# Attention and two MLPs on one core: order of small copies around the low-rank mix, at the first scores and at the first Strassen product

## What was changed

- First cluster rows: the last 256 columns of the k rows are turned into a free stretch of PSUM beside the q rows, and ScalarE copies them; VectorE copies only the first 512 columns. ScalarE copies the first 256 columns of the q rows, then those k columns, then the rest of the q rows. The first two tiles' second score part waits for the first two of these copies, the later tiles for the third.
- End of attention: the copy of `V_raw` to `V_parts` moves on ScalarE from tile step 6 to step 4, ahead of the weight copies, and its low part on VectorE from step 6 to step 4. The high part of the second down tile (`high_B(1)`) moves to after the sixth block of the mix; on GpSimd the low part (`low_B(1)`) comes behind all three last `normalize` calls.
- Mix: `turn_low(1)` is issued with the third cross product, ahead of the loop; `take_low(1)` is done ahead of the copy of the first block. `turn_low(i)` then waits for the low copy of block 0 at least.
- First product: `keep(1, 0)` comes ahead of `high_T(0, 3)` on ScalarE.

```diff
@@ -231,6 +231,7 @@
         clusters_stored = sem("clusters_stored")
         first_k_rows = sem("first_k_rows")
         first_q_rows = sem("first_q_rows")
+        first_cluster_cols = sem("first_cluster_cols")
         head_ready = pair("head_ready")
         scores = sem("scores")
         maxed = sem("maxed")
@@ -320,6 +321,11 @@
 
             return psum[0:C, (4 + i) * BANK:(4 + i) * BANK + S // 2].bitcast(BF16)
 
+        LATE = 4 * P
+
+        def late_k_rows():
+            return psum[0:C, 4 * BANK + S // 2:5 * BANK].bitcast(BF16)
+
         def pair_bank(par, m):
 
             return 7 - (par + m) % 2
@@ -725,10 +731,9 @@
                 first_low_A(i)
             prepare(0, range(2))
             low_B(0)
-            normalize(NH // 2 - 1, 1, B - 1, 0)
+            for m in range(NT // 2):
+                normalize(NH // 2 - 1, 1, B - 1, m)
             low_B(1)
-            for m in range(1, NT // 2):
-                normalize(NH // 2 - 1, 1, B - 1, m)
             prepare(1, (0, 3, 4))
             for q in range(1, NQ):
                 few = q + 1 == NQ or plain(q + 1)
@@ -810,17 +815,16 @@
                     if not (last and j > 3):
                         exp_tile(n + 2, i + 2, h + (j + 2) // NT)
                     if last and j == 4:
+                        act.wait_ge(mix_loaded, 4 * 16)
+                        nc.scalar.copy(V_parts[:], V_raw[:]).then_inc(V_high, 1)
                         for k in range(2):
                             high_A(0, k)
-                        for d in range(2):
-                            high_B(d)
+                        high_B(0)
                     if prep and high and j == (4 if first else 3):
                         high_qk(g + 1 + par, 1 - par)
                     if j == 7:
                         take_weighted(h, par, 2)
                     if last and j == 6:
-                        act.wait_ge(mix_loaded, 4 * 16)
-                        nc.scalar.copy(V_parts[:], V_raw[:]).then_inc(V_high, 1)
                         nc.scalar.activation(cent_stat[:, 7:8], descending[:, 0:1], ACT.Sigmoid)
 
 
@@ -900,7 +904,10 @@
             act.wait_ge(const_mem, 10)
             nc.scalar.copy(U_turn[:, :, 0:P], identity[:].unsqueeze(1).broadcast_to([P, NT, P])).then_inc(U_laid, 1)
             act.wait_ge(clusters_turned, 1)
-            nc.scalar.copy(q_B[0][D:D + C, :], first_rows(0)).then_inc(clusters_out, 1)
+            first_two = slice(0, 2 * P)
+            nc.scalar.copy(q_B[0][D:D + C, first_two], first_rows(0)[:, first_two]).then_inc(first_cluster_cols, 1)
+            nc.scalar.copy(k_B[0][D:D + C, LATE:S], late_k_rows()).then_inc(first_cluster_cols, 1)
+            nc.scalar.copy(q_B[0][D:D + C, 2 * P:S], first_rows(0)[:, 2 * P:S]).then_inc(clusters_out, 1)
             act.wait_ge(first_q_rows, 2)
             high_qk(1, 0)
             exp_tile(0, 0, 0)
@@ -1001,6 +1008,7 @@
 
 
             take_low(0)
+            take_low(1)
             for i in range(NX):
                 b, c = i // KT, i % KT
                 act.wait_ge(mix_up, i + 1)
@@ -1010,10 +1018,12 @@
                     act.wait_ge(mix_crossed, KT)
                 nc.scalar.copy(X_row(b, c).rearrange("p (a t n) -> p a t n", a=2, n=P),
                                mix_slot(i)[:, :, :, 0:P]).then_inc(x_joined, 1)
-                if i + 1 < NX:
+                if 0 < i < NX - 1:
                     take_low(i + 1)
                 act.wait_ge(x_joined, i + 1)
                 nc.scalar.copy(act_hi[:, b, c, :], X_row(b, c)).then_inc(mix_hi, 1)
+                if i + 1 == UP_AT:
+                    high_B(1)
                 if i + 1 == UP_AT:
                     tile(0, 0)
                 if i + 1 == NX - 1:
@@ -1025,10 +1035,12 @@
             prepare(1, (3,))
             high_T(0, 2)
             prepare(1, (4,))
+            keep(1, 0)
             high_T(0, 3)
             for q in range(1, NQ):
                 few = q + 1 == NQ or plain(q + 1)
-                keep(q, 0)
+                if q > 1:
+                    keep(q, 0)
                 if q > 1:
                     high_B(2 * q - 1)
                 prepare(q + 1, range(1))
@@ -1234,7 +1246,7 @@
                         add_parts(h, par, (j - 4) // 2)
                     if last and j == 5:
                         sum_low(0)
-                    if last and j == 6:
+                    if last and j == 4:
                         dve.wait_ge(V_high, 1)
                         nc.vector.tensor_tensor(V_parts[2 * R:R3, :], V_raw[2 * R:R3, :],
                                                 V_parts[2 * R:R3, :].bitcast(F32), ALU.subtract).then_inc(V_split, 1)
@@ -1269,7 +1281,7 @@
             nc.vector.scalar_tensor_tensor(qk_lo[1][:], qk_raw[1][:], scale_rows[:, 0:1], qk_hi[1][:].bitcast(F32),
                                            ALU.mult, ALU.subtract).then_inc(qk_split, 1)
             dve.wait_ge(clusters_turned, 1)
-            nc.vector.tensor_copy(k_B[0][D:D + C, :], first_rows(1)).then_inc(first_k_rows, 1)
+            nc.vector.tensor_copy(k_B[0][D:D + C, 0:LATE], first_rows(1)[:, 0:LATE]).then_inc(first_k_rows, 1)
             max_tile(0, 0)
             max_tile(1, 1)
             add_sims(1, 1)
@@ -1749,8 +1761,8 @@
                 pe.wait_ge(low_split, i + 1)
                 if i == 0:
                     pe.wait_ge(parts_added, NTILE // 2 - 1)
-                if i >= 2:
-                    pe.wait_ge(low_taken, i - 1)
+                if i:
+                    pe.wait_ge(low_taken, max(i - 1, 1))
                 if i > UP_AT:
                     pe.wait_ge(x_joined, i - 1)
                 at = low_at(i)
@@ -1809,6 +1821,7 @@
                             weigh(h + 1, 1 - par, 0, 0, clustered=prep)
                         if last:
                             mix_cross(2)
+                            turn_low(1)
                         turn_back(h, par, 2)
 
             pe.wait_ge(cent_split, 2)
@@ -1829,16 +1842,18 @@
             pe.wait_ge(clusters, 3)
             for i in range(2):
                 for t in range(NT):
-                    last = nc.tensor.transpose(first_rows(i)[:, t * P:(t + 1) * P], cluster_rows[:, i, t, :],
-                                               identity_bf[:])
+                    dst = late_k_rows()[:, t * P - LATE:(t + 1) * P - LATE] if i and t * P >= LATE else (
+                        first_rows(i)[:, t * P:(t + 1) * P])
+                    last = nc.tensor.transpose(dst, cluster_rows[:, i, t, :], identity_bf[:])
             last.then_inc(clusters_turned, 1)
             keep_warm(15)
             pe.wait_ge(first_q_rows, 2)
-            pe.wait_ge(clusters_out, 1)
+            pe.wait_ge(first_cluster_cols, 2)
             pe.wait_ge(first_k_rows, 2)
             for n in range(2):
                 score(n, n, parts=(1,))
             compare(0, 1, 1)
+            pe.wait_ge(clusters_out, 1)
             for n in range(3):
                 score(n + 2, n + 2)
                 if n == 2:
@@ -1857,7 +1872,8 @@
                 mix_back(i)
                 if i and i + 2 < NX:
                     mix_cross(i + 2, banks=(0,))
-                turn_low(i + 1)
+                if i:
+                    turn_low(i + 1)
                 if i and i + 2 < NX:
                     mix_cross(i + 2, banks=(1,))
                 if i + 1 == UP_AT:
```

## The program it belongs to

```python
def _attn_ref(q, k, v, centroids):           # clusters by cosine similarity, 16 centroids a head
    q_assign = argmax(einsum('bhsd,hcd->bhsc', q_n, c_n), -1)   # q_n, k_n, c_n: normalized rows
    k_assign = argmax(einsum('bhsd,hcd->bhsc', k_n, c_n), -1)
    scores = where(q_assign[..., :, None] == k_assign[..., None, :], scale * q @ k.T, -1e9)
    return softmax(scores) @ v

def _moe_ref(x, U, V, w_ch1, w_ch2):
    u = x + ((x.transpose(0, 2, 1) @ U) @ V).transpose(0, 2, 1)     # the mix
    return u + maximum(u @ w_ch1, 0) @ w_ch2                        # first MLP

def _moe2_ref(x, w_in, conv_w, w_out):
    h = maximum(x @ w_in, 0)
    gate = sigmoid(conv3_along_rows(h, conv_w))
    return (h * gate) @ w_out
```

## The kernel as it stood

| | before |
|---|---|
| median of 3 runs, us | 663.54 (663.23 to 664.33) |
| the profiled execution, its own time, us | 663.63 |
| its span in the trace, us | 661.8 |
| granted TensorE clock, mean | 0.997 |
| TensorE busy, us (share of the span) | 651.8 (98%) |
| VectorE busy | 468.5 (71%) |
| ScalarE busy | 417.0 (63%) |
| GpSimd busy | 286.2 (43%) |
| chain that ended last: TensorE, VectorE, issue, ScalarE | 93%, 3%, 1%, 1% |

### Profiler output for the unedited kernel

One profiled execution on the slowest core, in us unless ns is written; L12 is line 12 of the kernel. 1 busy time (PEld: TensorE's weight loads), 2 busy tenths in 40 slices (PEclk: granted clock), 3 DMA queues, 4 the chain that ended last, 5 costly groups with the idle time before them and its releaser, 6 DMA issues.

```text
span 661.8 us, 12959 instructions
## 1 busy us (share of the span) xinstructions
PE 651.8 (98%) x4228; PEld 609.8 (92%) x4228; DVE 468.5 (71%) x819; ACT 417.0 (63%) x881; POOL 286.2 (43%) x340
## 2 busy tenths in 40 slices
PE   8999999999999999999999999999999999999997
PEld 7899999999999998989999899999999999999986
DVE  7899999999999987864444766444443478867565
ACT  6788888888888787754444364355443447556554
POOL 5456666555566344165555455777754100000000
PEclk9899999999999999999999999999999999999999
DMA  5566444556653321012222222222211212221422
GB/s 159 135 164 154 127 123 122 129 145 148 144 137 102 93 93 65 1 49 64 63 66 77 68 73 82 62 71 64 64 65 33 58 55 65 65 65 64 128 80 95
DMA packets 36238, 59.85 MB, mean 90 GB/s; under 512 B 7968, under 2 KB 14336, under 8 KB 36192
## 3 DMA queue, kind: packets, MB, share of 16 engines
q1 hardware_dynamic: 35968, 59.03, 31.9%
q10 hardware_dynamic: 224, 0.23, 0.1%
HBM read 36.72 MB, written 4.62 MB: 62 GB/s over the span
## 4 chain that ended last, share of the span: by engine, by line
PE 93%; DVE 3%; issue 1%; ACT 1%; POOL 0%; ACTq 0%; DVEq 0%
PE psum L1702 19%; PE psum L1672 16%; PE psum L1634 11%; PE psum L1560 10%; PE psum L1720 10%; PE psum L1594 10%; PE psum L1572 9%; PE psum L1535 3%; PE psum L1742 2%; PE psum L1605 2%; DVE x L1364 1%; DVE probs_T_lo L1172 1%; PE psum L1766 0%; DVE neg_max L1161 0%; PE psum L1547 0%
## 5 line engine op out<-in xcount | busy, mean ns | idle before, releaser
L1172 DVE TENSOR_TENSOR probs_T_lo<-psum,probs_T_hi 128x384 fp32r<-128x384 f32 x192 | 97.6, 550 | 5.7 <-ACT probs_T_hi L787 5.5
L1161 DVE TENSOR_REDUCE neg_max<-psum 128x1 f32<-128x768 f32 x96 | 91.4, 953 | 10.4 <-PE psum L1560 7.4
L777 ACT ACTIVATE probs<-psum,neg_max 128x768 f32<-128x768 f32 x96 | 87.6, 913 | 4.9 <-DVE neg_max L1161 4.3
L1572 PE MATMUL psum<-identity,probs 128*128 128x128 f32 x576 | 80.2, 275 | 0.9 <-DVE probs_T_lo L1172 0.8
L1594 PE MATMUL psum<-probs_T_hi,v_parts 128*128 128x256 f32 x288 | 79.2, 305 | 0.0
L1594 PE MATMUL psum<-probs_T_lo,v_parts 128*128 128x256 f32 x288 | 72.3, 280 | 0.0
L1560 PE MATMUL psum<-k_A,q_A 128*128 128x512 f32 x192 | 70.4, 369 | 1.2 <-ACT probs L777 0.5
L1572 PEld LDWEIGHTS psum<-identity,probs 128*128 128x128 f32 x576 | 66.2, 142 | 2.0 <-issue 1.5
L698 POOL TENSOR_TENSOR k_B<-rawB,q_B 128x512 fp32r<-128x512 f32 x32 | 41.6, 1300 | 60.2 <-ACT q_B L858 60.2
L1560 PE MATMUL psum<-k_B,q_B 80*128 80x512 f32 x192 | 61.2, 342 | 0.2 <-DVE k_B L1272 0.2
L787 ACT CAST probs_T_hi<-psum 128x384 fp32r<-128x384 f32 x96 | 46.0, 479 | 23.2 <-PE psum L1572 22.2
(11 more groups left out here) (229 smaller groups left out, 1867.0 us busy)
## 6 DMA issues: line engine op xcount, KB each, us to landing
rawB<-in_moe_w_ch SPq DMA_DIRECT2D x32, 256.0 KB, 2.6
k_A<-qk_hi SPq DMA_DIRECT2D x30, 192.0 KB, 4.3
rawA<-in_moe_w_ch SPq DMA_DIRECT2D x16, 256.0 KB, 3.1
qk_raw<-in_moe_w_ch SPq DMA_DIRECT2D x16, 256.0 KB, 3.2
rawA<-in_moe_w_in SPq DMA_DIRECT2D x16, 256.0 KB, 3.0
rawB<-in_moe_w_out SPq DMA_DIRECT2D x16, 256.0 KB, 2.6
qk_raw<-in_q SPq DMA_DIRECT2D x16, 192.0 KB, 3.2
v_raw<-in_v SPq DMA_DIRECT2D x16, 192.0 KB, 2.4
```

Source lines behind the costliest of these rows:

```text
L777: nc.scalar.activation(probs[s][:], psum[:, s * 2 * BANK:s * 2 * BANK + S], ACT.Exp, bias=neg_max[:, i % 4:i % 4 + 1], scale=1.0, accum_ou ...
L1161: nc.vector.tensor_reduce(neg_max[:, i % 4:i % 4 + 1], psum[:, s:s + S], AX.X, ALU.max, negate=True).then_inc(maxed, 1)
L1172: nc.vector.tensor_tensor(lo[:, t0:t1, cols], bank(b, (t1 - t0) * P).rearrange("p (t n) -> p t n", n=P), hi[:, t0:t1, cols].bitcast(F32), ...
L1572: last = nc.tensor.transpose(psum[:, at:at + P], probs[i % 2][:, t * P:(t + 1) * P], identity[:])
```

## A guess before measuring

The prediction took TensorE, busy 98% of the span, to bound the kernel. Its terms, 0.27 (first scores) + 0.7 (mix) + 0.75 (first kept product) = 1.7 us, took 663.54 to 661.8 us, range 660.8 to 663.1.

## On the chip

Change in run time: -0.42%.

The changed kernel takes 661.19 us (median of 6 runs, 660.62 to 662.08), and the kernel before 664.0 us beside it (6 runs, 663.23 to 664.94). The ratio is 0.9958 with a 95% interval of 0.9945 to 0.9971: faster by 1.9 to 3.7 us. The traces differ by 2.5 us (661.8 and 659.3).

The account below looks back on a forecast made before the run.

Parts of the forecast that it names:

- the start: First scores: with the VectorE copy cut to 512 columns, estimated at 0.65 us, they start about 0.27 us sooner.
- the mix: End of attention: of about 1.3 us of TensorE waits some 0.7 us stay as gain.
- the kept product: Third Strassen product: copying the first kept product sooner removes a 0.55 us wait and slow restart, counted as 0.75 us.
- TensorE as the limit: Whole kernel: TensorE is busy 98% of the span, so the change pays only where it stands idle or restarts.
- The first low transpose: In the mix: TensorE's 0.36 us wait, put down to VectorE's subtraction beside GpSimd's second low part, should go.
- The second low copy: In the mix: TensorE's 0.94 us wait behind ScalarE's first block copy shrinks to about 0.6 us.
- third low copy: In the mix: it comes about 0.3 us late, as ScalarE's order becomes copy, split, copy.
- The strongest objection: First product limited by VectorE's own chain, mix keeping only 0.36 us: about 662.8 us; chance of within 0.2% 0.29.

## Looking back

### Why the prediction was right in its total and off in its parts

The prediction was 661.8 us, 1.7 us less than before, in a range of 660.8 to 663.1; the time is 661.19 us. By the traces the change is worth 1.7 us in the two places below. That this equals the forecast total is partly luck: the 0.27 us charged for the start did not come, and the mix and the kept product gave 0.18 and 0.05 us more than was charged for them.

The main cause of the outcome is TensorE standing idle less at two places, the mix and the third Strassen product. The first cross product to the first up product takes 19.94 us instead of 20.82, and from there to pair 2's first product 25.44 us instead of 26.24: 0.88 + 0.80 = 1.7 us. A kernel with these parts alone, and the cluster rows copied whole, has a span of 659.1 us, as the whole change has (659.3), and measured 0.22% faster than the kernel before (interval 0.09% to 0.34%).

Point by point:

- **TensorE as the limit.** The prediction counted only where TensorE waited. That held: what was gained in the mix was still there at pair 2, and the two waits that went altogether, of 0.36 and 0.55 us, gave their own length and the slow restart behind it. The restart is what the idle time in the trace leaves out: in an unbroken row a matmul starts before the one ahead of it ends (0.34 us long, 0.17 us apart), and behind a gap it does not, and the first one took 0.41 us.
- **The first low transpose.** The wait of 0.36 us was put down to a VectorE subtraction of 0.19 us that took 1.20 us beside GpSimd's second low part. That is the cause at one remove: what TensorE waited for last was VectorE's sum of two attention parts, which stands behind the subtraction and ended at 254.60 us, 0.14 us before the transpose. With GpSimd's part moved the subtraction took 0.32 us, the sum ended at 253.62 and the wait was gone. VectorE and GpSimd still collided, one instruction sooner: the cast ahead of the subtraction took 0.77 us instead of 0.35 beside GpSimd's first low part, at no cost, since VectorE then waited 0.15 us for TensorE. With only the moves undone, 1.20 and 0.36 us were both back. The moves, alone in the mix, are worth 0.48 us: the wait and the restart. On the mechanism the Trainium skill ("SBUF — State Buffer", section "Who interferes with whom") says that a VectorE instruction with two inputs in SBUF contends with a GpSimd instruction that reads SBUF; by that rule, the trace agrees (1.20 us against 0.19 us, the end coming with the end of GpSimd's 1.28 us).
- **The second low copy.** The wait of 0.94 us was expected to shrink to 0.6 us, since the next cross product needs the same copy of the first block; it is 0.49 us, and taking the low sums first is worth 0.37 us by itself. A third low copy that comes 0.3 us late was expected too, from adding the durations of ScalarE's split and copy (0.83 and 0.79 us). No such wait came: the two overlap, the copy begins at 257.98 while the split lasts to 258.07, the low copy begins at 258.67, and the third product with V starts at 259.00 with no idle time. But that 0.3 us is not what made the forecast small, for it is not in the sum: 0.36 and 0.94 less 0.6 is 0.7 already. The term that was mis-sized is the 0.7 us for the mix, which measured 0.88. It counted the first wait without its restart (0.36 us, where 0.48 was gained), though the kept product was charged with one, and it took the wait that stays for 0.1 us too long.
- **The first kept product.** Charged with 0.75 us, it gives 0.8 us in the changed kernel, and 0.77 us with that part alone. ScalarE copied at 281.06, as soon as the input was there, and the third product followed at 284.00 without a wait. The strongest objection, that VectorE's own chain would be the next limit, was wrong: its join ended at 285.69, and the fourth product started at 286.09.
- **The start.** Charged with 0.27 us. The VectorE copy fell from 0.95 to 0.68 us as estimated (0.65), and from the turned rows to the scores it took 1.70 us instead of 2.00. But the step failed as a term of the sum: it took for granted that the rows are turned as early as before, and in all four traces with this part the transfer that TensorE waits for before them took 3.7 to 4.3 us, and 2.6 to 2.7 in the four without it. Among the traces whose granted clock was 1.00 from 17 to 20 us, the mix began 0.4 to 1.2 us later with the rows in pieces (247.43 to 247.76 us against 246.58 to 247.00). With this part alone the kernel took 662.82 us against 662.97, no difference (the interval reaches from 1.3 us faster to 0.7 us slower). So it gained nothing that shows, and in the traces it lost. The Trainium skill ("Runtime: NRT & Kernel Launch", section "Instruction fetch mechanics") says that each engine's instructions are fetched in blocks by its own DMA queue, and calls the cost of crossing a block mostly hidden. The traces agree with the fetch as a DMA (one packet of 0.02 MB), and its place differs between the two groups of kernels; whether it is what held the transfer up stays open, and so does how often the landing is late in executions that were not profiled.
- **The rest of the measured gain.** The medians differ by 2.8 us, and the two parts explain 1.7. The other 1.1 us is within the scatter of equal code: the kernel before measured 664.0 us in 6 runs beside the changed one, and 662.97 us in 35 and 662.82 us in 23 later runs. Much of that scatter goes with the clock, as 9 of the 35 runs have a mean granted clock below 0.999 and take 663.43 to 665.84 us, and the other 26 have a median of 662.57. The first profile of the kernel before is of the lowered kind (0.997), and 1 of the changed kernel's 6 runs is; the clock of the six runs beside it is not on record, so what share of the 1.1 us it had stays open. In the trace pair the surplus lies at the start (0.5 us) and behind pair 2 (0.3 us). At the start the old trace had TensorE at a granted clock of 0.56 from 17 to 20 us, and its mix began 1.0 to 1.4 us later than in the three other traces with the rows copied whole, and the new one began its first scores 0.98 us later. The kernel before, run again, had the clock at 1.00 there, and lost 1.25 us to a late weight tile at 629 us instead. The idea that the cluster rows in pieces keep the clock up does not hold either: it was below 0.999 in 12 of 42 runs with the pieces and in 24 of 92 without.

### What to carry to other kernels

A wait of the busiest engine is worth its length plus the slow restart (0.36 us gave 0.48, and 0.55 gave 0.77), if the next thing it needs is there: check that next need first, as the copy of the first block here kept 0.49 of 0.94 us. Charge the restart at every wait, or at none. Adding the durations of neighbouring instructions of one engine overstates its order of work; take the distance of their starts. Where equal code scatters by a microsecond, read a change of that size from stretches of the trace between fixed instructions, which for the mix and for the stretch behind it agreed within 0.05 us over all traces with the same code there, and not from a pair of spans.

### What the runs showed of the hardware

- Copying 16 rows from PSUM in pieces costs little: the 256-column pieces took 0.36 and 0.35 us on ScalarE and started 0.27 us apart, and VectorE's copy of 512 columns took 0.68 us against 0.95 us for 768.
- The granted clock fell to 0.50 in a profile where TensorE had waited 1.80 us for the first transfer, and also (0.56) in one where it had just waited 0.46 us, and it stayed at 1.00 in one with a wait of 1.34 us for the same transfer; a wait's length alone did not settle it.
- Beside a 1.28 us instruction of GpSimd a VectorE subtraction of 128x32 took 1.20 us instead of 0.19, and in the kernels with the moves a cast of 128x64 took 0.77 us instead of 0.35.
- Adding a few instructions near the start went with another time for the first instruction fetch, and with a transfer of 192 KB that took 3.7 to 4.3 us instead of 2.6 to 2.7 us.
